# Zero products in two gaps of the first tile, the last two output products taken bank by bank, and two sums ahead of low parts

## What was changed

It does four things. The zeros move from `x_hi` to `wp_hi`, which is written only later, so that zero products can still be run once the tile's activations are there. Two zero products are put ahead of `values(0, 3)` and three ahead of the first hidden product `hidden(0, 0)`. The output products `use(15, 22)` and `use(15, 12)` become `use_last`, which takes the six terms of one bank together, bank after bank, in place of three terms of each bank twice. On VectorE `mix` comes ahead of low parts and of mixed inputs in six steps of the second block, and at the end `low(15, 12)` ahead of `copy_out(1, 1)`.

```diff
+    zeros = wp_hi[:, 0, 0:BANK]
...
-            nc.gpsimd.memset(x_hi[:, 0:P].bitcast(F32), 0.0).then_inc(first_zeros_made, 1)
+            nc.gpsimd.memset(zeros[:, 0:P].bitcast(F32), 0.0).then_inc(first_zeros_made, 1)
...
-            def keep_warm(n):
+            def keep_warm(n, to=warm_ps):
 
                 for _ in range(n):
-                    nc.tensor.matmul(warm_ps, x_hi[:, 0:P], x_hi[:, :], start=True, stop=True)
+                    nc.tensor.matmul(to, zeros[:, 0:P], zeros, start=True, stop=True)
...
                 values(0, 2)
+                keep_warm(2)
                 values(0, 3)
                 scores(1, 1)
+                keep_warm(3)
                 hidden(0, 0)
...
+            def use_last():
+
+                j, b = STEPS - 1, (STEPS - 1) % 2
+                pe.wait_ge(act_lo_done, act_count(j, 22))
+                pe.wait_ge(act_lo_done, act_count(j, 12))
+                for i in range(3):
+                    for c in (22, 12):
+                        chunk = c // 10 - 1
+                        for m, (a, w) in enumerate(((act_hi, wo_hi), (act_hi, wo_lo), (act_lo, wo_hi))):
+                            last = nc.tensor.matmul(out_ps[3 + i][:, :], a[c][:, i * P:(i + 1) * P], w[b][:, chunk, :],
+                                                    start=False, stop=(c == 12 and m == 2))
+                        if i == 2:
+                            last.then_inc(out_done, 1)
+                    if i < 2:
+                        last.then_inc(out_ready, 1)
...
             use(STEPS - 1, 21)
-            use(STEPS - 1, 22)
-            use(STEPS - 1, 12)
+            use_last()
...
-            nc.vector.memset(x_hi[:, P:BANK].bitcast(F32), 0.0).then_inc(zeros_made, 1)
+            nc.vector.memset(zeros[:, P:BANK].bitcast(F32), 0.0).then_inc(zeros_made, 1)
...
             low(0, 11)
-            wa_raw_low(1)
             mix_project(1, 21)
             mix(0, 22)
             mix(0, "u4")
             mix(0, 21)
+            wa_raw_low(1)
+            mix(0, 12)
             wa_sums_low(1)
             low(0, 22)
             low(0, 21)
-            mix(0, 12)
             for j in range(1, STEPS):
...
                 low(j, 11)
+                mix(j, 22)
+                mix(j, "u4")
                 if j in X_SET_LATE:
                     x_set_low(1, X_SET_LATE[j])
                 elif j in MIX_LATE:
                     mix_x(1, MIX_LATE[j])
-                mix(j, 22)
-                mix(j, "u4")
                 mix(j, 21)
...
             mix(STEPS - 1, 12)
+            low(STEPS - 1, 12)
             copy_out(1, 1)
-            low(STEPS - 1, 12)
```

More of the change, by code:

```diff
@@ L1110, in _ @@
             for _ in range(5):
-                nc.tensor.matmul(warm_ps[:, 0:P], x_hi[:, 0:P], x_hi[:, 0:P], start=True, stop=True)
+                nc.tensor.matmul(warm_ps[:, 0:P], zeros[:, 0:P], zeros[:, 0:P], start=True, stop=True)
             pe.wait_ge(zeros_made, 1)
```

## The computation

```python
def _attn_ref(q, k, v, n_global, n_local):        # 2 x 8 heads x 768 x 64
    scores = scale * np.matmul(q, k.transpose(0, 1, 3, 2)) + bias    # bias = -slope * dist
    scores = np.where(keep, scores, -1000000000.0)                   # 8 global keys, 96 local ones
    a = np.exp(scores - np.max(scores, axis=-1, keepdims=True))
    a = a / (np.sum(a, axis=-1, keepdims=True) + 1e-09)
    return np.matmul(a, v)

def _moe_ref(x, w_in, w_out, g_ln):               # 1536 x 512, 512 x 1024, 1024 x 512
    h = x @ w_in
    e = np.exp(h - np.max(h, axis=-1, keepdims=True))
    solu = h * e / (np.sum(e, axis=-1, keepdims=True) + 1e-09)
    mu = np.mean(solu, axis=-1, keepdims=True)
    var = np.mean((solu - mu) ** 2, axis=-1, keepdims=True)
    return ((solu - mu) / np.sqrt(var + 1e-06) * g_ln) @ w_out

def _moe2_ref(x, w_in, w_out):                    # 1536 x 512, 512 x 2048, 2048 x 512
    h = x @ w_in
    return (h * (1.0 / (1.0 + np.exp(-h)))) @ w_out
```

## Baseline

| what | before |
|---|---|
| median time of 3 runs | 470.03 us (469.7 to 470.17) |
| the profiled execution's own time | 471.22 us |
| its span | 469.4 us |
| TensorE (PE) busy | 462.5 us, 99% |
| VectorE (DVE) busy | 320.0 us, 68% |
| ScalarE (ACT) busy | 269.7 us, 57% |
| GpSimd (POOL) busy | 213.0 us, 45% |
| chain that ended last | PE 94%, DVE 2%, DMA 1%, ACT 1% |
| mean granted TensorE clock | 0.996 of full |
| store of one output bank, issue to landing | 2.0 us median |

### One profiled run, no edit

One profiled execution on the slowest core, in us unless ns is written; L12 is line 12 of the kernel. 1 busy time (PEld: TensorE's weight loads), 2 busy tenths in 40 slices (PEclk: granted clock), 3 DMA queues, 4 the chain that ended last, 5 costly groups with the idle time before them and its releaser, 6 DMA issues.

```text
span 469.4 us, 7810 instructions
## 1 busy us (share of the span) xinstructions
PE 462.5 (99%) x2710; PEld 408.0 (87%) x2710; DVE 320.0 (68%) x710; ACT 269.7 (57%) x571; POOL 213.0 (45%) x296
## 2 busy tenths in 40 slices
PE   8899999999999999999999999999999999999997
PEld 5678888888888999999888888888999999999995
DVE  6787677787676799899666856674566455645542
ACT  5787788887785485535645354544554445444522
POOL 6547787899463364005552255234423442244200
PEclk9899999999999999999999999999999999999999
DMA  8995333333100200022220222022043220220003
GB/s 231 283 298 147 98 101 96 91 92 99 39 7 1 89 1 1 1 89 91 89 75 16 91 89 75 16 91 89 24 160 133 89 92 0 89 91 0 1 1 135
DMA packets 14753, 38.78 MB, mean 83 GB/s; under 512 B 1896, under 2 KB 1896, under 8 KB 14712
## 3 DMA queue, kind: packets, MB, share of 16 engines
q1 hardware_dynamic: 14552, 37.88, 26.0%
q10 hardware_dynamic: 160, 0.37, 0.3%
HBM read 35.10 MB, written 3.15 MB: 81 GB/s over the span
## 4 chain that ended last, share of the span: by engine, by line
PE 94%; DVE 2%; DMA 1%; ACT 1%; issue 0%; SPq 0%; POOL 0%; DVEq 0%; POOLq 0%
PE hidden_ps L1152 24%; PE hidden_ps L991 15%; PE even_ps L1175 9%; PE side_ps L1175 9%; PE odd_ps L1175 9%; PE even_ps L1029 6%; PE odd_ps L1029 6%; PE odd_ps L974 4%; PE odd_ps L940 4%; PE even_ps L924 2%; PE side_ps L1003 2%; PE side_ps L924 2%; DMA q_raw<-q_t 1%; PE odd_ps L934 1%; PE odd_ps L970 1%
## 5 line engine op out<-in xcount | busy, mean ns | idle before, releaser
L886 POOL TENSOR_TENSOR wo_lo<-w_raw,wo_hi 128x512 fp32r<-128x512 f32 x32 | 41.4, 1315 | 169.0 <-ACT wo_hi L1426 169.0
L1438 ACT ACTIVATE act_hi<-mix_c 128x384 fp32r<-128x384 f32 x64 | 33.6, 525 | 98.1 <-DVE mix_c L1816 97.0
L713 POOL TENSOR_SCALAR probs<-probs,exp_inv 128x232 f32<-128x232 f32 (+1 forms) x92 | 45.0, 506 | 18.1 <-DVE exp_inv L1597 17.2
L1251 ACT ACTIVATE probs<-logits,low_logit 128x232 f32<-128x232 f32 (+1 forms) x96 | 44.2, 463 | 5.1 <-DVE low_logit L1583 3.4
L1816 DVE TENSOR_TENSOR mix_u<-hidden_ps,mix_p 128x384 f32<-128x384 f32 x16 | 8.9, 558 | 51.1 <-PE hidden_ps L1152 51.1
L991 PE MATMUL hidden_ps<-w_in_hi,x_hi 128*128 128x512 f32 x96 | 42.1, 438 | 0.8 <-DVE x_lo L1696 0.8
L1821 DVE TENSOR_TENSOR act_lo<-mix_c,act_hi 128x384 fp32r<-128x384 f32 x64 | 35.6, 558 | 6.8 <-ACT mix_c L1439 6.1
L991 PE MATMUL hidden_ps<-w_in_hi,x_lo 128*128 128x512 f32 x96 | 38.3, 399 | 0.0
L991 PE MATMUL hidden_ps<-w_in_lo,x_hi 128*128 128x512 f32 x96 | 38.2, 398 | 0.0
L1439 ACT ACTIVATE mix_c<-mix_c 128x384 f32<-128x384 f32 x64 | 32.5, 508 | 0.0
L1787 DVE TENSOR_TENSOR sums_lo<-w_sums,wa_hi 128x1024 fp32r<-128x1024 f32 x16 | 19.6, 1225 | 15.2 <-ACT wa_hi L1416 15.1
(11 more groups left out here) (223 smaller groups left out, 1422.6 us busy)
## 6 DMA issues: line engine op xcount, KB each, us to landing
w_raw<-w SPq DMA_DIRECT2D x16, 1024.0 KB, 4.9
k_raw<-k_t SPq DMA_DIRECT2D x23, 232.0 KB, 3.8
v_sb<-v_win SPq DMA_DIRECT2D x10, 448.0 KB
out<-out_sb SPq DMA_DIRECT2D x12, 256.0 KB, 2.0
q_raw<-q_t SPq DMA_DIRECT2D x23, 128.0 KB, 3.9
w_in_raw<-w_in SPq DMA_DIRECT2D x4, 512.0 KB, 7.0
w_out_f<-w_out SPq DMA_DIRECT2D x4, 512.0 KB, 8.3
v_sb<-v_win SPq DMA_DIRECT2D x4, 128.0 KB
```

The costliest lines, as they stand in the source:

```text
L713: last = nc.gpsimd.tensor_scalar(probs[p][:, e, 0:wide_of(t)], probs[p][:, e, 0:wide_of(t)], exp_inv[:, p, e:e + 1], 0.0, ALU.mult, ALU.add)
L886: nc.gpsimd.tensor_tensor(wo_lo[j % 2][:, c, :], w2_raw[j % 2][:, c, BANK:2 * BANK], wo_hi[j % 2][:, c, :].bitcast(F32), ALU.subtract).the ...
L1251: last = nc.scalar.activation(probs[p][:, e, 0:wide_of(t)], logits[b][:, e, 0:wide_of(t)], ACT.Exp, scale=-1.0, bias=low_logit[:, b, e:e + ...
L1438: nc.scalar.activation(act_hi[c][:, :], mix_c[c][:, :], ACT.Silu)
```

## On the chip

About level: a run takes 0.13% more time than it did.

| what | before | after |
|---|---|---|
| median time, 20 runs each | 470.07 us (469.7 to 471.16) | 470.58 us (470.36 to 471.23) |
| ratio, 95% interval | | 1.0013 (1.0007 to 1.0019) |
| profiled execution, its own time | 471.22 us | 470.57 us |
| its span | 469.4 us | 468.8 us |
| TensorE busy | 462.5 us | 462.3 us |

The change made the kernel 0.5 us slower, where 1.3 us less were forecast. Yet the profiled span after is shorter than the one before. The two agree once the third row is read: the profiled execution of before took 1.15 us more than the median of its kernel, that of after took its median.

A forecast was written before the change was run, and what follows sets the result against it. TensorE, busy for 99% of the span, was taken to bound the kernel. From 470.03 us, 1.15 us for the clock's fall and 0.15 us for less crowded stores were subtracted, giving 468.7 us, range 468.1 to 469.8 us.

The forecast's parts named there:

- the class within 0.2%: Whole kernel: a time within 0.2% of before, chance 0.31; faster by over 0.2% had 0.66, slower 0.03.
- The fall of the clock: First tile, behind two TensorE gaps (0.53 and 0.78 us): clock 0.82, 0.50, 0.82 in 2 us windows; expected to go.
- the zero products fill the gaps and hold the clock: First tile: two and three new zero products fill most of the 0.53 and 0.78 us gaps, so the fall goes.
- 1.72 us of work is lost: First tile, three windows of 2 us: full-speed TensorE work lost to the lower clock, 2 x (0.18 + 0.50 + 0.18).
- at most 1.22 us would pass through VectorE: VectorE's masks of tile 2 start earlier by at most the 1.22 us it idled there; 1.15 us counted.
- taken for fixed by loads and ScalarE: VectorE's work ahead of tile 2's masks (weights' low parts, reciprocals) hangs on loads and ScalarE, limiting the gain to 1.22 us.
- the new order on VectorE releases nobody who waits: Second block: TensorE waits for nothing between 180 and 455 us, so VectorE's earlier sums were given no gain.
- the last bank's products, copy and store stay: Kernel's end: last product stays 18 products after the start of the last two; last copy (0.69 us) and store remain.
- The 0.15 us for less crowded stores: Kernel's end: two banks before the last are copied and stored earlier; less crowded stores may give 0.15 us.
- The rival that the prediction named: First tile: clock falls anyway, zero products at 1.2 GHz delay the first hidden product some 0.5 us; about 470.4 us.

## Afterwards

### Why the prediction was wrong

It forecast 1.3 us less (468.7 us); measured were 0.5 us more (470.58 against 470.07 us, ratio 1.0013, interval 1.0007 to 1.0019). Two steps failed: a gain was counted that the usual execution does not have to give, and a cost was put at nothing. The outcome, 0.13% slower, lies in the class within 0.2%, to which it gave 0.31.

**The main cause of the loss.** In step 0 of the second block, the change moved two calls on VectorE, the low parts of step 1's raw weights (`raw_lo`) and the last sum (`mix(0, 12)`), to a place shortly ahead of two low parts of activations (`act_lo`). That slid these two under GpSimd's `wo_lo`. VectorE and GpSimd then hold each other up: the two low parts took 3.21 us in place of 1.07, GpSimd's two operations 3.38 in place of 2.54, and TensorE, which needs the second low part, waited 0.88 us at 226 us. This order alone, put into the kernel before, cost 0.77 us (470.51 beside 469.74). With GpSimd held back until the low parts were done, and VectorE's order as changed, the wait was gone and the time level with before (469.82 beside 469.87).

How the two came to overlap is seen in an unchanged execution of the kernel before, on VectorE and GpSimd:

```profile
216.01 1.23 DVE L1772 TENSOR_TENSOR raw_lo<-w_raw,wa_hi 128x512 fp32r<-128x512 f32 x1
...
221.81 1.07 DVE L1821 TENSOR_TENSOR act_lo<-mix_c,act_hi 128x384 fp32r<-128x384 f32 x2
...
218.80 0.74 POOL L878 TENSOR_TENSOR w_sums<-w_raw,w_sums 128x256 f32<-128x256 f32 x1
...
223.32 2.54 POOL L886 TENSOR_TENSOR wo_lo<-w_raw,wo_hi 128x512 fp32r<-128x512 f32 x2 [3.78 <-ACT wo_hi L1426]
```

The low parts end at 222.88, 0.44 us before `wo_lo` starts. After the change they start at 223.19, 1.38 us later, and `wo_lo` starts at 222.60, 0.72 us earlier. Both moves come from the same edit, for the order alone, put into the kernel before, gives 223.17 and 222.58. The low parts are late because `raw_lo` used to run where VectorE now idles, 1.94 us ahead of `x_f`; now it stands behind that wait, and with the last sum it takes VectorE from 220.51 to 222.06 us, when `sums_lo` starts:

```profile
217.96 0.96 DVE L1685 TENSOR_TENSOR x_f<-odd_ps,kept_sum 128x768 f32<-128x768 f32 x1 [1.94 <-PE odd_ps L1030]
...
220.51 0.68 DVE L1790 TENSOR_TENSOR raw_lo<-w_raw,wa_hi 128x512 fp32r<-128x512 f32 x1
```

And `wo_lo` is early because, with `raw_lo` moved away from GpSimd's weight sums, these no longer stretch (they end at 218.82 in place of 219.54), so ScalarE rounds their result sooner (218.86 in place of 219.57), then the activations, then `wo_hi` (221.48 in place of 222.20), which releases `wo_lo`. Without the collision the low parts would have ended near 224.3 us (223.19 plus 1.07), over a microsecond before TensorE came to them at 225.67 (226.55 less the wait of 0.88).

That the operations took turns, and did not share and slow down evenly, is read from their ends in the changed kernel. Taken one by one, the two `wo_lo` end at 224.42 and 225.99 us and the two low parts at 224.84 and 226.41, each 0.42 us behind a `wo_lo`. At half speed the first low part, 0.55 us long alone, would have ended near 224.3, ahead of the first `wo_lo`. This `wo_lo` itself took 1.82 us in place of 1.29, although the first low part was still held up: it had started beside `sums_lo`, which also reads two SBUF tiles, had begun 0.54 us earlier and kept its usual 1.22 us. The Trainium skill, page "SBUF — State Buffer", section "Who interferes with whom", says that a VectorE instruction with two SBUF inputs contends with a GpSimd instruction that reads SBUF. The same page of the Trainium skill, section "Summary: rules for kernel authors", says that the second one to issue then blocks until the first finishes; the trace agrees, for a low part reads two SBUF tiles and took up to 1.65 us in place of 0.55. The Trainium skill says too, in "Who interferes with whom" on that page, that a VectorE instruction with at most one SBUF input, outside certain modes, does not contend; a `mix`, which reads one PSUM bank and one SBUF tile, took 0.54 us beside GpSimd's sums at 226.33 us and 0.55 to 0.56 elsewhere, so the trace agrees here too.

**Step by step.**

1. *The fall of the clock, taken for an everyday one.* The prediction read a granted clock of 0.82, 0.50 and 0.82 in three windows, and counted 1.15 us of gain. The fall is real, but it belongs to some executions only: of 67 of the kernel before, 6 showed a mean clock of 0.996 (median 471.07 us), and 61 showed 0.999 or 1.000 (median 469.82 us). The sign stood in the table before the prediction: the profiled execution took 471.22 us, 1.19 us over the median of 470.03, about as much as the gain that was counted. This is the step that failed first: the size of a fall was about right (1.25 us measured), but the median had none to win back, and the zero products alone left it where it was (470.01 beside 469.87).
2. *That the zero products fill the gaps and hold the clock.* Right as far as it was tried: both gaps are filled, the products behind them start on time, and no kernel with them showed a clock below 0.999 in 65 executions, while those without them showed 0.996 in 7 of 79 (the kernel before in 6 of 67, the one with the order of step 0 alone in 1 of 12). What they are worth is the tail of the distribution: 1.25 us in 6 of 67 executions, an estimated 0.11 us on the mean, which no run resolves. The Trainium skill, page "TensorE: Matmul & The Clock Gate", Part 1, "What's actually happening", says that how many products run at the half clock differs from run to run of one kernel; it speaks of a kernel's start, and the executions here show the like behind the gaps at 14.5 to 17 us.
3. *That 1.72 us of work is lost, of which at most 1.22 us would pass through VectorE.* The loss was taken too large: in the profiled executions of before and after, TensorE's first hidden product starts 0.10 us apart (16.92 and 16.82 us) and the one at the end of the fall 1.39 us apart (21.73 and 20.34), so the fall took some 1.29 us. What passed was sized too small: the low parts of tile 1 moved by 1.37 us. VectorE's wait for TensorE shrank from 1.22 to 0.26 us, and the work ahead of it, taken for fixed by loads and ScalarE, ended 0.40 us earlier. The two errors nearly cancel, so that 1.15 us lies near the 1.25 us that an execution with the fall costs; that is luck.
4. *That the new order on VectorE releases nobody who waits, and so counts for nothing.* This is the step that hid the loss. TensorE's idle time bounds what an earlier operation can gain, and not what a later one can lose. The edit also put two low parts behind other operations and moved their neighbours on GpSimd, and neither was checked against the moment when TensorE needs them: 0.77 us. Nor is it so that nobody waits. The list of TensorE's waits shows none from 180 to 455 us, but in an unchanged execution of the kernel before a product of step 1 starts 0.48 us behind the one ahead of it, where these follow each other by 0.23 us, and it starts 0.05 us after VectorE's `mix_u` has ended (236.33 us), which stood behind a `late_x_lo` of 0.95 us:

```profile
235.90 0.40 PE L1175 MATMUL odd_ps<-wo_hi,act_lo 128*128 128x512 f32 x1
236.38 0.44 PE L1152 MATMUL hidden_ps<-own_x_hi,wa_hi 128*128 128x384 f32 x1
...
234.45 0.95 DVE L1764 TENSOR_TENSOR late_x_lo<-x_f,late_x_hi 128x768 fp32r<-128x768 f32 x1
...
235.78 0.55 DVE L1816 TENSOR_TENSOR mix_u<-hidden_ps,mix_u 128x384 f32<-128x384 f32 x1
```

   With step 0's order put back in the changed kernel, so that the sums of the other steps still come early, the two follow each other by 0.23 us (235.72 and 235.95). So the earlier sums are worth some quarter of a microsecond in the trace; the median of that kernel was 0.24 us under before (469.63 beside 469.87), which its interval (0.9985 to 1.0003) does not resolve.
5. *That the last bank's products, copy and store stay.* Right: the last copy starts 3.12 us before the end of the span after (465.68 to 468.8), 3.10 before. The 0.15 us for less crowded stores did not come.

The rival that the prediction named, a clock that falls all the same with zero products at 1.2 GHz, did not happen in any of the 65 executions; the loss came from another place.

### What to carry to other kernels

Set the profiled execution's own time beside the median before reading a cost from its trace: what only an unusually long execution shows is not in the median to be won. When an operation is moved on one engine, look for what then runs beside it on the engine that it can hold up, and at both sides of the swap: what moves ahead, and what falls behind. An engine's busy time can hold waiting: an operation at three times its usual length is a row to follow. And an empty list of waits is no proof that an engine never pauses: compare the starts of like operations as well.

### What the runs showed of the hardware

A low part of 128x384 from two SBUF tiles took 0.55 us alone and up to 1.65 beside GpSimd's `wo_lo`, and ended 0.42 us behind it; GpSimd's operations stretched as well, 3.38 us for two in place of 2.54; the profile counts all of it as busy. `raw_lo` (128x512) took 0.68 us free and 1.23 beside GpSimd's sums. The granted clock fell behind gaps of 0.53 and 0.78 us in one execution, and stayed at 2.4 GHz behind gaps of 0.54 and 0.94 us in another of the same kernel; 6 of 67 executions of it showed the mean clock of 0.996 that goes with the fall, and took 1.25 us more in the median.
